# A fused convolution and two feed-forward layers: softmax of block 0 alone, reversed taps, six weight pieces and new orders in the opening

**Profiler page.** How to read it: one execution, slowest core, us unless ns; L and a number is a source line. 1 busy time by engine, 2 the same in 40 slices (tenths; PEclk the granted TensorE clock), 3 DMA queues, 4 the chain that set the end, 5 groups by cost and what they waited for, 6 DMA issues and landing times.

```text
span 1406.8 us, 21014 instructions
## 1 busy us (share of the span) xinstructions
PE 1382.7 (98%) x7328; PEld 1235.7 (88%) x7328; DVE 1167.5 (83%) x1522; ACT 1080.7 (77%) x1455; POOL 390.9 (28%) x281
## 2 busy tenths in 40 slices
...
DMA packets 12667, 32.41 MB, mean 23 GB/s; under 512 B 1620, under 2 KB 7506, under 8 KB 12624
## 3 DMA queue, kind: packets, MB, share of 16 engines
...
## 4 chain that ended last, share of the span: by engine, by line
PE 91%; DVE 7%; ACT 1%; issue 1%; DMA 0%; SPq 0%; DVEq 0%; ACTq 0%
PE dn L876 39%; PE bank L865 10%; PE bank L866 10%; PE bank L867 10%; PE bank L870 10%; PE bank L871 10%; PE bank L885 2%; DVE num L784 1%; DVE num L781 1%; DVE num L797 1%; DVE den L792 1%; DVE num L803 1%; DVE den L782 1%; DMA x_in<-in_x_dram 0%; ACT num L643 0%
## 5 line engine op out<-in xcount | busy, mean ns | idle before, releaser
L876 PE MATMUL dn<-dn_w,num 128*128 128x192 f32 x2048 | 372.7, 326 | 1.2 <-DVE num L803 1.2
L876 PEld LDWEIGHTS dn<-dn_w,num 128*128 128x128 f32 x2048 | 338.8, 190 | 8.1 <-DVE num L803 2.1
L641 ACT ACTIVATE den<-bank,coef 128x512 f32<-128x512 f32 x256 | 175.8, 687 | 168.2 <-PE bank L871 164.8
L876 PE MATMUL dn<-dn_w,glu 128*128 128x192 f32 x1536 | 279.6, 326 | 0.0
L781 DVE TENSOR_TENSOR num<-num,bank 128x512 f32<-128x512 f32 x256 | 174.9, 683 | 105.7 <-ACT num L643 104.6
L876 PEld LDWEIGHTS dn<-dn_w,glu 128*128 128x128 f32 x1536 | 255.1, 190 | 4.2
L797 DVE SCALAR_TENSOR_TENSOR num<-num,coef,seed 128x1024 f32<-128x1024 f32 x128 | 166.8, 1303 | 50.0 <-ACT seed L664 49.5
L643 ACT ACTIVATE num<-bank,coef 128x512 f32<-128x512 f32 x256 | 200.0, 781 | 0.0
L589 POOL TENSOR_TENSOR conv<-conv,prod 128x768 f32<-128x768 f32 x70 | 128.3, 1833 | 222.2 <-DVE den L792 101.3
L782 DVE SCALAR_TENSOR_TENSOR den<-den,coef,bank 128x512 f32<-128x512 f32 x256 | 190.0, 742 | 0.0
L784 DVE SCALAR_TENSOR_TENSOR num<-num,coef,bank 128x512 f32<-128x512 f32 x256 | 190.0, 742 | 0.0
(11 more groups left out here) (124 smaller groups left out, 2028.8 us busy)
## 6 DMA issues: line engine op xcount, KB each, us to landing
...
```

The source lines that it names most:

```text
L641: act.activation(chunk(den, c % 8), h, ACT.Abs, scale=B_RAW[:, 1:2])
L876: done = pe.matmul(banks[:, j // 2, j % 2 * D:(j % 2 + 1) * D], acts[:, j * P:(j + 1) * P], w, start=first and j % 2 == 0, stop=last, skip ...
```

**Old kernel.**

- time, median of 3 runs: 1409.03 us (1408.75 to 1412.4)
- time of the profiled execution: 1408.61 us
- its span: 1406.8 us
- PE busy: 1382.7 us (98%)
- DVE busy: 1167.5 us (83%)
- ACT busy: 1080.7 us (77%)
- POOL busy: 390.9 us (28%)
- chain that ended last: PE 91%, DVE 7%, ACT 1%, issue 1%

**Computes.**

```python
w = softmax(weight_gen, axis=-1)                      # (2, 4096, 8 heads, 7 taps), sum + 1e-9
x = einsum('bshk,bskhg->bshg', w, windows_of_7(x_pad))   # causal: row s and the 6 rows before it
x = x.reshape(8192, 192)

h = x @ w_in                                          # 192 -> 2048
P = a[0] + a[1]*h + a[2]*h**2 + a[3]*h**3
Q = 1 + |b[0]|*|h| + |b[1]|*h**2
x = (P / (Q + 1e-6)) @ w_out                          # 2048 -> 192

xn = x / sqrt(mean(x*x) + 1e-6) * rms_g
out = (silu(xn @ w_gate) * (xn @ w_val)) @ w2_out     # 192 -> 1536 -> 192
```

**Change tried.**

- The softmax ahead of the lists covers the taps of block 0 alone, and the logits of block 1 come in a transfer of their own: block 1's softmax is done in five separate steps, peak and inverse on VectorE, exponential on ScalarE, subtraction and normalisation on GpSimd.
- The zeroing of the halo's edge rows goes from VectorE to GpSimd.
- Block 0's tap products run from tap 6 (a partition's own rows only) down to tap 0 (all halo rows); the halo comes in two parts with semaphores of their own. TensorE transposes the first three products singly, and then two sums of two, where it was one single product and three sums.
- The up1 weights come in six pieces instead of four. VectorE takes the low part of pieces 0 to 2, GpSimd of pieces 3, 4 and 5.
- The opening's lists of all four compute engines are written anew. In ScalarE's loop list `root 3 1` stands behind three linear steps instead of ahead of them, and `silu 9 3` ahead of `square 2 1`.

```diff
@@ -58,8 +58,8 @@
 square 4 2, x_high 1 1, square 5 2, abs 6 2, silu 0 3, silu 1 3, abs 7 2, silu 2 3, silu 3 3, exp 0 0,
 linear 0 1, root 6 2, root 7 2, square 6 2, silu 4 3, linear 1 1, square 7 2, linear 2 1, linear 3 1,
 abs 0 1, linear 4 1, silu 5 3, linear 5 1, abs 1 1, root 0 1, root 1 1, square 0 1, square 1 1, linear 6 1,
-silu 6 3, abs 2 1, linear 7 1, ss 0 2, silu 7 3, abs 3 1, silu 8 3, root 2 1, root 3 1, linear 8 1, linear 9 1,
-linear 10 1, square 2 1, silu 9 3, abs 4 1, silu 10 3, linear 11 1, silu 11 3, square 3 1, xn_high 0 2,
+silu 6 3, abs 2 1, linear 7 1, ss 0 2, silu 7 3, abs 3 1, silu 8 3, root 2 1, linear 8 1, linear 9 1,
+linear 10 1, root 3 1, silu 9 3, square 2 1, abs 4 1, silu 10 3, linear 11 1, silu 11 3, square 3 1, xn_high 0 2,
 abs 5 1, xn_high 1 2, linear 12 1, linear 13 1, root 4 1, root 5 1, linear 14 1, x_high 0 0, linear 15 1, y 0 3,
 """)
@@ -80,74 +80,73 @@
 
 
 PE_OPENING = opening("""
-up1 0 0, up1 1 0, up1 2 0, up1 3 0, up1 4 0 < up1 0 0, up1 5 0 < up1 1 0, tap 0 1, up1 6 0 < up1 4 0,
-up1 7 0 < up1 5 0, up1 8 0 < up1 2 0, tap 1 1, up1 9 0 < up1 6 0, down1 0 0, up1 10 0 < up1 7 0,
-up1 11 0 < up1 3 0, tap 2 1, tap 3 1, tap 4 1, up1 12 0 < up1 9 0, tap 5 1, up1 13 0 < up1 11 0, tap 6 1,
-down1 1 0, up1 14 0 < up1 10 0, up1 15 0 < up1 8 0, down1 2 0, down1 3 0, down1 4 0, down1 5 0,
...
+up1 0 0, up1 1 0, up1 2 0, up1 3 0, up1 4 0 < up1 0 0, up1 5 0 < up1 1 0, tap 0 1, tap 1 1, up1 6 0 < up1 4 0,
+up1 7 0 < up1 5 0, up1 8 0 < up1 2 0, up1 9 0 < up1 6 0, tap 2 1, up1 10 0 < up1 7 0, up1 11 0 < up1 3 0,
+down1 0 0, tap 3 1, tap 4 1, tap 5 1, up1 12 0 < up1 9 0, tap 6 1, up1 13 0 < up1 11 0, up1 14 0 < up1 10 0,
+up1 15 0 < up1 8 0, down1 1 0, down1 2 0, down1 3 0, down1 4 0, down1 5 0, down1 6 0, down1 7 0, down1 8 0,
...
 """)
 
 ACT_OPENING = opening("""
-linear 0 0, linear 1 0, linear 2 0, linear 3 0, table 0 0, abs 0 0, linear 4 0, root 0 0, linear 5 0, abs 1 0,
-square 0 0, root 1 0, square 1 0, abs 2 0, linear 6 0, linear 7 0, piece 4 0, root 2 0, linear 8 0, linear 9 0,
-square 2 0, abs 3 0, piece 5 0, linear 10 0, root 3 0, linear 11 0, abs 4 0, piece 6 0, square 3 0, root 4 0,
...
+linear 0 0, linear 1 0, piece 4 0, linear 2 0, linear 3 0, linear 4 0, abs 0 0, table 0 0, linear 5 0, root 0 0,
+square 0 0, abs 1 0, linear 6 0, piece 5 0, linear 7 0, root 1 0, abs 2 0, square 1 0, root 2 0, square 2 0,
+piece 6 0, abs 3 0, linear 8 0, linear 9 0, linear 10 0, root 3 0, linear 11 0, abs 4 0, square 3 0, piece 7 0,
...
 """)
 
 DVE_OPENING = opening("""
-horner 0 0, horner 1 0, horner 2 0, horner 3 0, horner 4 0, horner 5 0, py 0 0, qy 0 0, qy 1 0, py 1 0,
-horner 6 0, newton 0 0, horner 7 0, horner 8 0, newton 1 0, py 2 0, qy 2 0, horner 9 0, horner 10 0,
-horner 11 0, newton 2 0, py 3 0, peak 0 2, qy 3 0, horner 12 0, horner 13 0, inverse 0 2, qy 4 0, py 4 0,
...
+horner 0 0, horner 1 0, horner 2 0, horner 3 0, horner 4 0, horner 5 0, qy 0 0, py 0 0, horner 6 0, horner 7 0,
+newton 0 0, qy 1 0, py 1 0, qy 2 0, py 2 0, newton 1 0, horner 8 0, horner 9 0, horner 10 0, horner 11 0,
+newton 2 0, py 3 0, qy 3 0, peak 0 2, horner 12 0, horner 13 0, x_low 0 1, newton 3 0, py 4 0, qy 4 0, py 5 0,
...
 """)
 
 POOL_OPENING = opening("""
-mul 0 1, mul 1 1, mul 2 1, mul 3 1, mul 4 1, low 0 0 < newton 0 0, mul 5 1 < newton 0 0, mul 6 1 < qy 2 0,
-low 1 0 < qy 2 0, low 2 0, less 0 2 < qy 3 0, low 3 0 < qy 3 0, low 4 0 < qy 3 0, norm 0 2 < py 5 0,
-mul 0 2 < newton 5 0, low 5 0 < newton 5 0, mul 1 2, mul 2 2, add 1 2, mul 3 2, add 2 2 < py 6 0,
...
+mul 0 1, low 0 0, mul 1 1, mul 2 1, mul 3 1, mul 4 1, mul 5 1 < py 0 0, low 1 0 < py 0 0, low 2 0 < newton 1 0,
+low 3 0 < newton 1 0, mul 6 1, low 4 0 < qy 3 0, low 5 0 < qy 3 0, less 0 2, low 6 0 < qy 5 0,
+norm 0 2 < qy 6 0, low 7 0 < qy 6 0, mul 0 2, mul 1 2, mul 2 2, add 1 2 < qy 7 0, mul 3 2 < newton 7 0,
...
 """)
 
 OPENED = 4
@@ -268,7 +267,7 @@
         xn_t = norm_rows[:, 0:SLOTS * (D + DB)].rearrange("p (j d) -> p j d", j=SLOTS)
         square = norm_rows[:, SLOTS * (D + DB):].rearrange("p (j d) -> p j d", j=SLOTS)
         y_out = sb("y_out", [P, SLOTS, D])
-        peaks, totals = sb("peaks", [P, 2 * SLOTS * H]), sb("totals", [P, 2 * SLOTS * H])
+        peaks, totals = sb("peaks", [P, SLOTS * H]), sb("totals", [P, SLOTS * H])
 
         ident = sb("ident", [P, P])
         coef = sb("coef", [P, 16])
@@ -286,12 +285,14 @@
         dn2 = ctx.enter_context(nc.psum_tensor("dn2", [P, 2, T], F32))
 
         small_in = sem("small_in")
-        wgen_first = sem("wgen_first")
+        wgen_first = [sem(f"wgen_first{n}") for n in range(2)]
         wgen_in = sem("wgen_in")
-        piece_in = [sem(f"piece_in{n}") for n in range(8)]
+        piece_in = [sem(f"piece_in{n}") for n in range(10)]
         down_in = [sem(f"down_in{n}") for n in range(2)]
         consts = sem("consts")
         halo0 = sem("halo0")
+        halo_near = sem("halo_near")
+        halo_far = sem("halo_far")
         coefs = sem("coefs")
         sm_peak = sem("sm_peak")
         sm_less = sem("sm_less")
@@ -345,30 +346,34 @@
         stored = sem("stored")
 
 
-        EARLY = 4 * P
+        EARLY, LATE = 4 * P, 10 * P
         up1_a, up1_b = num[:, 8 * T:8 * T + F1], num[:, 12 * T:12 * T + F1]
         PIECES = [
             ([w_in[0:DA, 0:EARLY]], up1_a[:, 0:EARLY], up1_ah[:, 0:EARLY], up1_al[:, 0:EARLY]),
             ([w_in[DA:D, 0:EARLY]] * 2, up1_b[:, 0:EARLY], up1_bh[:, 0:EARLY], up1_bl[:, 0:EARLY]),
-            ([w_in[0:DA, EARLY:F1]], up1_a[:, EARLY:F1], up1_ah[:, EARLY:F1], up1_al[:, EARLY:F1]),
-            ([w_in[DA:D, EARLY:F1]] * 2, up1_b[:, EARLY:F1], up1_bh[:, EARLY:F1], up1_bl[:, EARLY:F1]),
+            ([w_in[0:DA, EARLY:LATE]], up1_a[:, EARLY:LATE], up1_ah[:, EARLY:LATE], up1_al[:, EARLY:LATE]),
+            ([w_in[DA:D, EARLY:LATE]] * 2, up1_b[:, EARLY:LATE], up1_bh[:, EARLY:LATE], up1_bl[:, EARLY:LATE]),
+            ([w_in[0:DA, LATE:F1]], up1_a[:, LATE:F1], up1_ah[:, LATE:F1], up1_al[:, LATE:F1]),
+            ([w_in[DA:D, LATE:F1]] * 2, up1_b[:, LATE:F1], up1_bh[:, LATE:F1], up1_bl[:, LATE:F1]),
             ([w_gate[0:DA, :]], norm_rows[:, 0:F2], up2_ah[:, 0, :], up2_al[:, 0, :]),
             ([w_val[0:DA, :]], stage[:, 0, :], up2_ah[:, 1, :], up2_al[:, 1, :]),
             ([w_gate[DA:D, :]] * 2, stage[:, 1, :], up2_bh[:, 0, :], up2_bl[:, 0, :]),
             ([w_val[DA:D, :]] * 2, glu[:, :, :].rearrange("p a f -> p (a f)")[:, 0:F2], up2_bh[:, 1, :], up2_bl[:, 1, :]),
         ]
-        BY_DVE = 4
-        LOWS = 2 * (len(PIECES) - BY_DVE)
+        UP1_PIECES = 6
+        LOWS = 2 + 2 * (len(PIECES) - UP1_PIECES)
         DOWN = [(w_out.rearrange("(k p) d -> p k d", p=P), dn1_w), (w2_out.rearrange("(k p) d -> p k d", p=P), dn2_w)]
 
         def chunk(ring, n, width=1):
             return ring[:, n * T:(n + width) * T]
 
+        def taps_in(blk):
+
+            early = isinstance(blk, int) and blk < 2
+            return w_first[:, blk * SLOTS * HK:(blk + 1) * SLOTS * HK] if early else w_blk[:, :]
+
         def taps_of(k, blk):
-
-            early = isinstance(blk, int) and blk < 2
-            return (w_first[:, blk * SLOTS * HK:(blk + 1) * SLOTS * HK] if early else w_blk[:, :]).rearrange("p (a k) -> p a k", k=K)[:, :, k:k + 1]\
-                .broadcast_to([P, SLOTS * H, D // H])
+            return taps_in(blk).rearrange("p (a k) -> p a k", k=K)[:, :, k:k + 1].broadcast_to([P, SLOTS * H, D // H])
 
         def rows_of(k):
             return x_in[:, k * D:k * D + ROW].rearrange("p (a g) -> p a g", g=D // H)
@@ -403,27 +408,23 @@
             return bank[XPOSE_BANK[part]][:, :]
 
         def x_count(blk):
-            return blk * 16 + 80 if not isinstance(blk, int) or blk else 48
+            return blk * 16 + 48 if not isinstance(blk, int) or blk else 16
 
 
         def soft(blk):
-            taps, groups = (w_first, 2 * SLOTS * H) if isinstance(blk, int) and blk == 0 else (w_blk, SLOTS * H)
-            return taps[:, :].rearrange("p (a k) -> p a k", k=K), peaks[:, 0:groups], totals[:, 0:groups]
-
-        def soft_count(blk):
-            return blk if not isinstance(blk, int) or blk else 1
+            return taps_in(blk).rearrange("p (a k) -> p a k", k=K), peaks[:, :], totals[:, :]
 
         def over_taps(groups, taps):
             return groups.unsqueeze(2).broadcast_to(list(taps.shape))
 
         def less_peak(eng, blk):
             taps, peak, _ = soft(blk)
-            wait(eng, sm_peak, soft_count(blk))
+            wait(eng, sm_peak, blk + 1)
             eng.tensor_tensor(taps, taps, over_taps(peak, taps), ALU.subtract).then_inc(sm_less, 1)
 
         def normalise(eng, blk):
             taps, _, total = soft(blk)
-            wait(eng, sm_inverse, soft_count(blk))
+            wait(eng, sm_inverse, blk + 1)
             eng.tensor_tensor(taps, taps, over_taps(total, taps), ALU.mult).then_inc(sm_norm, 1)
 
         def zeros(eng, blk):
@@ -442,27 +443,36 @@
```

(164 more changed lines are left out.)

10 lines of the change are left out of this document (4 added, 6 removed).

**Outcome.** The kernel needs nearly the same time, 0.36% less.

The changed kernel takes 1405.12 us (median of 7 runs, 1404.38 to 1406.7) against 1409.4 us before; the ratio is 0.9964, 95% interval [0.9952, 0.9976], so it is faster by 0.36%. The profiled execution's span is 1404.9 us, before 1406.8 us.

A forecast was written before the change was run, and what follows sets the result against it. The prediction took TensorE to bound the steady state and VectorE the opening. A 2.3 us head start and 1.3 us from the new lists sum to 3.6 us off 1409.0, giving 1405.4 us, range 1401.8 to 1409.2.

The forecast's parts named there:

- The step that failed: ScalarE's moved steps in the loop: said to cost nothing while TensorE has no idle time; no gain was counted for them.
- The head start: Opening, before the up1 products: polynomials start near 20.5 us instead of 22.79, 2.3 us earlier.
- Its account of VectorE: Opening: one-block softmax steps roughly halve from 0.62 us; first product at 5.4 us, VectorE's end near 13.8 instead of 16.9.
- take the products from 6.3 us on: Opening, TensorE: five groups transposed back to back from 6.3 us, ending near 17.2 us, 2.0 us gained.
- the head start carries through because VectorE is full from there: After the polynomials start: VectorE is full, so the 2.3 us gained before them carries through.
- the new lists give 1.3 us more: Rewritten lists: they may take another 1.3 us from TensorE's waits.
- the slower side that the prediction had named: Between 60 and 120 us: TensorE waits longer for VectorE, losing twice the head start, about 1414 us; chance of slower 0.06.

**Why the time was forecast rightly, and for the wrong reasons.**

**Main cause.** The kernel is faster because of two entries in ScalarE's loop list, which the prediction had put at nothing. With that list alone changed in the kernel before it took 1404.65 us, ratio 0.9965 [0.9953, 0.9978]; with all of the change but that list it took 1409.35 us, ratio 1.0002 [0.9992, 1.0011]. A turn of the loop takes 83.65 instead of 84.03 us; twelve turns give 4.5 us, and the end of the loop another 0.4 us.

**The step that failed: as TensorE has no idle time in the loop, moving ScalarE's steps there costs nothing, and gains nothing.** The prediction read this from TensorE's busy time, 1170 of 1170 us. That figure hides short waits, because matmuls overlap in it and their ends are modelled. The waits stood in the view of the weight loads: in each turn one of 0.41 us for ScalarE's silu and one of 0.23 us for VectorE's horner step, and both are gone with the new list. With the silu alone ahead of the square the turn is 83.75 us and the kernel takes 1406.27 us; with the root alone moved it is 84.04 us and 1409.7 us. The silu's place is the larger part: the square of 1.08 us and a table load of 1.28 us stood between it and the linear step ahead of them, and a first-layer product could not have its bank until that silu had read it. The square is what left; the table load stays, and the new list has no fewer of them (94 between 400 and 1300 us in the kernel before and with the list alone changed). Moving the root lets the linear steps, and so the horner step, come about 1.0 us sooner, but the root is ahead of the silu in either order. Alone, it leaves the silu where it was in the turn, and TensorE waits there for 0.50 us instead of 0.23 and 0.41 us at two places.

That step of 1.28 us between two ScalarE functions is what the Trainium skill, page "ScalarE: Activation LUTs", section "What ACT_TABLE_LOAD costs", gives for the load itself (about 1283 ns). The same section of the Trainium skill adds a drain of about 1380 ns for every switch to a different set of tables. In the kernel before, a square ends at 438.93 us, the load starts at 438.95 and the silu at 440.24 us; no drain is to be seen in this trace, and the measurement decides.

**The head start: forecast at 2.3 us, not there at the end.** The prediction's own steps gave 2.0 us at the end of the transposes and 2.3 us at the first horner step, without saying which step gives the other 0.3 us. Its account of VectorE was near: with half the softmax and the products that need only own rows first, the first product starts at 5.58 us (5.4 forecast) instead of 7.75 us, though the softmax steps of 0.62 us fell to 0.39 us and did not quite halve. It then let TensorE take the products from 6.3 us on. TensorE was at its twenty warm-up products until 9.09 us (7.61 us in another execution), and five groups of 2.1 us stand behind them; they end at 19.62 us where 17.2 had been forecast. With twelve warm-up products the transposes start at 6.79 us, the first horner step at 21.08 us, and the kernel takes 1403.75 us. So the warm-up is the term that was left out. Between the medians lie 1.4 us, by the ratios to the kernel before 1.1 us, with intervals that overlap.

**That the head start carries through because VectorE is full from there, and that the new lists give 1.3 us more: neither is borne out.** No row gave the 1.3 us its size, and with the opening lists of before in the changed kernel it took 1405.73 us, ratio 0.9969, whose interval [0.9957, 0.9981] holds the changed kernel's 0.9964. From the first horner step to the same product of the loop, the kernel before and its three variants with another loop list take 210.2 to 210.4 us. The changed kernel and its variants with another loop list or a shorter warm-up take 211.3 to 212.6 us. What the head gains (the first horner step at 21.79 and 23.28 us against 22.79 to 23.91 us) this stretch gives back. One wait in it is plain, TensorE's longest: 6.38 us at 100 us, for the horner step that frees a bank, where the longest wait for such a step was 2.1 us before:

```profile
106.47 0.80 PE L887 MATMUL bank<-x_ah,up_ah 128*128 128x512 f32 x1 [6.38 <-DVE num L806]
```

Behind that wait TensorE also runs slower. Windows with the granted clock in the third column from the end, after and then before:

```profile
105.00:110.00 5.00, 2.89 (x7) 1.91 (x8) 5.00 (x9) 2.35 (x4) 3.76 (x3) 0.50 0.01 2
110.00:115.00 5.00, 5.00 (x25) 4.91 (x23) 5.00 (x8) 4.08 (x6) 4.29 (x3) 0.64 0.01 3
```
```profile
105.00:110.00 5.00, 3.38 (x9) 2.62 (x9) 5.00 (x9) 2.97 (x6) 5.00 (x4) 0.66 0.00 0
110.00:115.00 5.00, 5.00 (x32) 4.61 (x31) 5.00 (x9) 4.97 (x7) 5.00 (x4) 1.00 0.02 5
```

A granted clock of 0.50 is the 1.2 GHz level; over 80 to 120 us the mean is 0.87, before 0.96.

That is the slower side that the prediction had named (TensorE waits longer between 60 and 120 us), at about 1.7 us (the mean of the three stretches, 212.0 us, against 210.3 us) and not at twice the head start. But the lists aren't shown to be its cause: with the old lists in the new head the longest wait for a horner step is 3.0 us, the mean clock over 80 to 120 us is 0.92, and the stretch is 213.5 us, longer still. Each stretch is from one profiled execution, and those of 212.6 and 213.5 us from the slowest of seven runs, 1.6 and 1.8 us above their medians, so the 1.7 us are rough. Whether the smaller pieces, block 1's softmax in steps or lists that don't fit the head stretch it stays open.

**The sum.** 2.3 us of head start and 1.3 us from the lists, together 3.6 us, were forecast; next to nothing from the opening and 4.9 us from the loop were found, where the medians differ by 4.3 us. The total agrees by luck: two errors of about the same size had opposite signs.
